# First token tile rebuilt: tanh gates for three tiles ahead of step 0, its first product in plain fp32, and a later weight split

## The edit

- Tile 0 has buffers of its own for gates and state (`gate_first`, `hid_first`), laid where layer 2's first buffers are later. Its `up1` is one matmul per factor pair on raw fp32 weights and unsplit state, in place of three fp32r ones.
- The gates of tiles 0, 1 and 2 are made by `Tanh` and one affine step on ACT, and DVE's reciprocals for them are gone. All six tanhs and tile 1's affine steps stand ahead of step 0; so do the loads of those gates.
- Tile 1's scans move from steps 5 and 6 to steps 3 and 4, and `x1_round(1)` and `x1_rest(1)` from step 7 to step 5. `x1_round` itself is unchanged: it waits for `up1_done` to reach 8.
- The first weight matrix is split only once tile 0 has used it raw; three pieces of the second are rounded ahead of step 0, and POOL makes every rest. The order of loads changes with it.
- Outside tile 0, `r_sb` has one buffer in place of two. Four matmuls whose result is not used stand ahead of the first product.

```diff
...
@@ -17,6 +17,10 @@
 LAG_DOWN1, LAG_UP2, LAG_DOWN2 = 2, 10, 12
 LAG_RELU = LAG_UP2 + 1
+
+EARLY_GATES = 3
+
+AHEAD = 4
...
+
+        with nc.sbuf_tensor("r_odd", [P, GC, TOK], F32) as r_odd:
+            pass
         g2 = [sb(f"g2_{p}", [P, 2, GC, TOK], F32R) for p in ("hi", "lo")]
+        with nc.sbuf_tensor("hid_first", [P, KD, TOK], F32) as hid_first, nc.sbuf_tensor("gate_first", [P, KD, TOK], F32) as gate_first:
+            pass
         x2 = [sb(f"x2_{p}", [P, KD, TOK], F32R) for p in ("hi", "lo")]
         lin_sb = sb("lin_sb", [P, GC, TOK])
         p_sb = sb("p_sb", [P, 2, GC, TOK])
         q_sb = sb("q_sb", [P, 2, GC, TOK])
-        r_sb = sb("r_sb", [P, 2, GC, TOK])
+        r_sb = sb("r_sb", [P, GC, TOK])
         relu_sb = sb("relu_sb", [P, GC, TOK])
         gate_sb = sb("gate_sb", [P, KD, TOK])
         hid_sb = sb("hid_sb", [P, KD, TOK])
         y_sb = sb("y_sb", [P, KD, TOK])
-        coef = sb("coef", [P, 13])
+        coef = sb("coef", [P, 17])
         a_coef = [coef[:, i:i + 1] for i in range(4)]
         b0_abs, b1 = coef[:, 4:5], coef[:, 5:6]
         lb = coef[:, 6:8]
         lb_one = coef[:, 8:10]
         carry = coef[:, 10:12]
         q_one = coef[:, 12:13]
+        lb_mid, lb_half = coef[:, 13:15], coef[:, 15:17]
         h1 = ctx.enter_context(nc.psum_tensor("h1", [P, GC, TOK], F32))
         y1 = ctx.enter_context(nc.psum_tensor("y1", [P, KD, TOK], F32))
...
+        def r_of(n):
+            return r_odd if n < STEPS and n % 2 else r_sb
+
+        def hid_of(t):
+            return hid_sb if t else hid_first
+
+        def gate_of(t, k):
+
+            return (gate_first if t == 0 else y_sb if t == 2 else gate_sb)[:, k, 0:width(t)]
+
+        def scan_step(t):
+
+            return 3 if t == 1 else 5
...
-        use_lag = [0, LAG_DOWN1, LAG_UP2, LAG_DOWN2]
-        pieces = sorted(((w, q) for w in range(4) for q in range(WQ)),
-                        key=lambda p: (use_lag[p[0]] + p[1] * STEPS // WQ, p))
-
...
+        split_lag = [STEPS, LAG_DOWN1 + 1, LAG_UP2, LAG_DOWN2]
+        load_lag = [0, LAG_DOWN1, LAG_UP2, LAG_DOWN2]
+        both = [(w, q) for w in range(4) for q in range(WQ)]
+        pieces = sorted(both, key=lambda p: (split_lag[p[0]] + p[1] * STEPS // WQ, p))
+
+        SPLIT_AT = {0: (2,), 1: (3,), 2: (4,), 8: (5,), 9: (6,), 10: (7, 8), 11: (9,), 12: (10, 11), 13: (12,), 14: (13,), 15: (14,), 16: (15,)}
+        loads = [pieces.index(p) for p in sorted(both, key=lambda p: (load_lag[p[0]] + p[1] * STEPS // WQ, p))]
...
-            eng.dma_start(gate_sb[:, k, 0:width(t)], cols_of(t, f_cols)[:, k, :]).then_inc(f_loaded[k], 16)
+            done = {0: f0_loaded, 2: f2_loaded}.get(t, f_loaded)
+            eng.dma_start(gate_of(t, k), cols_of(t, f_cols)[:, k, :]).then_inc(done[k], 16)
+
+        def x0_in(eng, k):
+            eng.dma_start(hid_first[:, k, 0:HEAD], cols_of(0, x_cols)[:, k, :]).then_inc(x0_loaded[k], 16)
...
-                need(sp, x1lo_ready, t)
-                if t:
-                    sp.wait_ge(carried, t + 1)
+                if t > 1:
+                    sp.wait_ge(x1lo_ready, t - 1)
+                    sp.wait_ge(carried, t - 1)
                 sp.dma_start(hid_sb[:, :, 0:width(t)], cols_of(t, x_cols)).then_inc(x_loaded, 16)
-            load_f(0, 0)
+            gate_in(sp, 0, 0)
             sp.dma_start(coef[:, 0:8], coefs).then_inc(coef_in, 16)
-            load_x(0)
-            for c in range(2, len(pieces) // 2):
-                load_piece(sp, c)
-            for k in range(KD):
-                load_f(1, k)
+            x0_in(sp, 0)
+            load_piece(sp, loads[0])
+            gate_in(sp, 1, 0)
+            load_piece(sp, loads[1])
+            gate_in(sp, 2, 0)
+            load_piece(sp, loads[2])
             load_x(1)
-            for c in range(len(pieces) // 2, len(pieces)):
+            for c in loads[3:]:
                 load_piece(sp, c)
...
-                    split_wait(pe, pieces.index((w, n * WQ // STEPS)))
+                    pe.wait_ge(w_lo, pieces.index((w, n * WQ // STEPS)) + 1)
+
+            def up1_first(n):
+                pe.wait_ge(w_loaded[pieces.index((0, n * WQ // STEPS))], 16)
+                if n == 0:
+                    pe.wait_ge(scanned, KD)
+                need(pe, num_done, n - 1)
+                for c in range(GC):
+                    cols = slice((GC * n + c) * P, (GC * n + c + 1) * P)
+                    for k in range(KD):
+                        last = nc.tensor.matmul(h1_of(n)[:, c, 0:HEAD], win[0][2][:, k, cols], hid_first[:, k, 0:HEAD],
+                                                start=k == 0, stop=k == KD - 1)
+                last.then_inc(up1_done, 1)
             def up1(n):
                 t, s = divmod(n, STEPS)
-                weight_wait(0, n)
+                if t == 0:
+                    up1_first(n)
+                    return
+                weight_wait(0, n - STEPS)
                 if s == 0:
-                    pe.wait_ge(x1lo_ready, t + 1)
+                    pe.wait_ge(x1lo_ready, t)
                 need(pe, num_done, n - 1 if n <= STEPS else n)
                 up(h1_of(n), win[0][:2], x1, s, width(t)).then_inc(up1_done, 1)
...
+            pe.wait_ge(w_loaded[pieces.index((0, 0))], 16)
+            for _ in range(AHEAD):
+                nc.tensor.matmul(y2[:, 0, :], win[0][2][:, 0, 0:P], win[0][2][:, 0, 0:TOK], start=True, stop=True)
...
         def _(act):
-            act.preload_act_table_set("natural_log_exp_and_others")
+            act.preload_act_table_set("exp_and_others")
             gate_in(act, 0, 1)
-            for c in range(2):
-                load_piece(act, c)
+            x0_in(act, 1)
+            for t in (1, 2):
+                gate_in(act, t, 1)
+
+            def tanh_gate(t, k):
+                act.wait_ge((f0_loaded, f_loaded, f2_loaded)[t][k], 16)
+                g = gate_of(t, k)
+                act.activation(g, g, ACT.Tanh, scale=0.5).then_inc(gate_tanh, 1)
             def exp_gate(t, k):
-                act.wait_ge(f_loaded[k], 16 * (t + 1))
-                g = gate_sb[:, k, 0:width(t)]
+                act.wait_ge(f_loaded[k], 16 * (t - 1))
+                g = gate_of(t, k)
                 act.activation(g, g, ACT.Exp, scale=-1.0).then_inc(gate_exp, 1)
-                act.wait_ge(gate_exp, KD * t + k + 1)
+                act.wait_ge(gate_exp, KD * (t - EARLY_GATES) + k + 1)
                 act.activation(g, g, ACT.Identity, bias=1.0).then_inc(gate_plus1, 1)
             def affine_gate(t, k):
-                act.wait_ge(gate_recip, 2 * (KD * t + k + 1))
-                g = gate_sb[:, k, 0:width(t)]
-                act.activation(g, g, ACT.Identity, scale=lb_one[:, k:k + 1], bias=lb[:, k:k + 1]).then_inc(gate_ready, 1)
+
+                if t < EARLY_GATES:
+                    act.wait_ge(gate_tanh, KD * t + k + 1)
+                    scale, bias = lb_half, lb_mid
+                else:
+                    act.wait_ge(gate_recip, 2 * (KD * (t - EARLY_GATES) + k + 1))
+                    scale, bias = lb_one, lb
+                g = gate_of(t, k)
+                act.activation(g, g, ACT.Identity, scale=scale[:, k:k + 1], bias=bias[:, k:k + 1]).then_inc(gate_ready, 1)
             def x1_round(t):
                 act.wait_ge(scanned, KD * (t + 1))
@@ -353,28 +411,28 @@
                 act.activation(q_sb[:, n % 2, :, 0:wide(n)], h, ACT.Abs, scale=b1).then_inc(abs_done, 1)
             def reciprocal(n):
-                q, r = (z[:, n % 2, :, 0:wide(n)] for z in (q_sb, r_sb))
+                q, r = q_sb[:, n % 2, :, 0:wide(n)], r_of(n)[:, :, 0:wide(n)]
                 act.wait_ge(signed_done, n + 1)
                 act.activation(q, q, ACT.Abs).then_inc(q_done, 1)
                 act.wait_ge(q_done, n + 1)
-                g1lo_wait(act, n - 2)
+                g1lo_wait(act, n - 2 if n <= STEPS else n - 1)
                 act.activation(r, q, ACT.Ln, bias=q_one).then_inc(ln_done, 1)
                 act.wait_ge(ln_done, n + 1)
                 act.activation(r, r, ACT.Exp, scale=-1.0).then_inc(recip_done, 1)
             for k in range(KD):
-                exp_gate(0, k)
-            round_piece(0)
+                tanh_gate(0, k)
             act.wait_ge(coef_ready, 1)
             for k in range(KD):
                 affine_gate(0, k)
-                if k == 0:
-                    round_piece(1)
+            for t in (1, 2):
+                for k in range(KD):
+                    tanh_gate(t, k)
+            act.preload_act_table_set("natural_log_exp_and_others")
+            for c in range(3):
+                round_piece(c)
             for k in range(KD):
-                act.wait_ge(scanned, k + 1)
-                act.activation(x1[0][:, k, 0:HEAD], hid_sb[:, k, 0:HEAD], ACT.Copy).then_inc(x1hi_first[k], 1)
-            for c in range(2, EARLY.stop + 1):
-                round_piece(c)
+                affine_gate(1, k)
             for n in range(GROUPS + LAG_DOWN2 + STEPS):
```

(133 more changed lines are left out.)

## What the kernel has to compute

```python
# attention part: a gated running state over S = 6080 tokens, D = 256
f = lower_bound + (1 - lower_bound) * sigmoid(f_logit)
h[t] = f[t] * h[t-1] + (1 - f[t]) * x[t]          # x1 = all h[t]
# layer 1, w_in [256, 2048], w_out [2048, 256]
h = x1 @ w_in
P = a0 + a1*h + a2*h**2 + a3*h**3
Q = 1 + |b0|*|h| + |b1|*h**2
x2 = (P / (Q + 1e-6)) @ w_out
# layer 2, weights of the same shapes
out = relu(x2 @ w_in2)**2 @ w_out2
```

## Where the time went without the edit

| | |
|---|---|
| time, median of 3 | 1123.85 us (1123.44 to 1125.42) |
| profiled execution | 1124.51 us, span 1122.7 us |
| PE busy | 1060.4 us (94%) |
| DVE busy | 977.5 us (87%) |
| ACT busy | 886.5 us (79%) |
| POOL busy | 246.4 us (22%) |
| DMA | 27.83 MB, mean 25 GB/s |

### One profiled run, no edit

How to read it: one execution, slowest core, us unless ns; L and a number is a source line. 1 busy time by engine, 2 the same in 40 slices (tenths; PEclk the granted TensorE clock), 3 DMA queues, 4 the chain that set the end, 5 groups by cost and what they waited for, 6 DMA issues and landing times.

```text
span 1122.7 us, 12086 instructions
## 1 busy us (share of the span) xinstructions
PE 1060.4 (94%) x4608; PEld 876.0 (78%) x4608; DVE 977.5 (87%) x818; ACT 886.5 (79%) x894; POOL 246.4 (22%) x108
## 2 busy tenths in 40 slices
PE   3756999999999999999999999999999999999998
PEld 2545787888888888888888888888888888888876
DVE  7998899899899999899899989989989989878622
ACT  6766888878878888888888788888878887787654
POOL 1323332212122121212122121212122121212000
PEclk9888999999999999999999999999999999999999
DMA  9100000001000001001001000000000000000000
GB/s 319 51 19 19 1 17 22 17 10 29 20 9 29 20 10 29 1 20 38 1 20 35 4 19 20 19 19 19 20 20 19 19 20 1 1 19 1 1 19 19
DMA packets 16600, 27.83 MB, mean 25 GB/s; under 512 B 1184, under 2 KB 6048, under 8 KB 16544
## 3 DMA queue, kind: packets, MB, share of 16 engines
q1 hardware_dynamic: 15856, 25.80, 7.3%
q10 hardware_dynamic: 688, 1.28, 0.3%
HBM read 20.84 MB, written 6.23 MB: 24 GB/s over the span
## 4 chain that ended last, share of the span: by engine, by line
PE 70%; DVE 19%; issue 5%; ACT 5%; DMA 0%; DVEq 0%; ACTq 0%
PE h L216 36%; PE y L216 35%; DVE p_sb L451 3%; DVE lin_sb L448 3%; DVE g_hi L458 3%; DVE gate_sb L417 2%; DVE q_sb L460 2%; DVE p_sb L467 2%; DVE g_lo L469 2%; ACT q_sb L353 1%; ACT lin_sb L351 1%; ACT relu_sb L341 1%; DVE x_lo L441 1%; ACT relu_sb L345 1%; DVE relu_sb L464 0%
## 5 line engine op out<-in xcount | busy, mean ns | idle before, releaser
L550 POOL TENSOR_TENSOR g_lo<-relu_sb,g_hi 128x1024 fp32r<-128x1024 f32 (+1 forms) x85 | 203.4, 2393 | 717.1 <-ACT q_sb L353 697.7
L216 PE MATMUL h<-x_hi,win_hi 128*128 128x512 f32 (+1 forms) x768 | 302.5, 394 | 35.6 <-DVE x_lo L491 16.5
L216 PE MATMUL y<-g_hi,wout_hi 128*128 128x512 f32 (+1 forms) x768 | 302.6, 394 | 23.6 <-POOL g_lo L543 14.3
L216 PE MATMUL h<-x_lo,win_hi 128*128 128x512 f32 (+1 forms) x768 | 300.7, 392 | 0.0
L216 PE MATMUL y<-g_hi,wout_lo 128*128 128x512 f32 (+1 forms) x768 | 300.7, 391 | 0.0
L216 PE MATMUL y<-g_lo,wout_hi 128*128 128x512 f32 (+1 forms) x768 | 300.6, 391 | 0.0
L216 PE MATMUL h<-x_hi,win_lo 128*128 128x512 f32 (+1 forms) x768 | 300.2, 391 | 0.0
L341 ACT ACTIVATE relu_sb<-h 128x1024 f32<-128x1024 f32 (+1 forms) x96 | 97.8, 1019 | 166.2 <-PE h L216 151.9
L216 PEld LDWEIGHTS h<-x_hi,win_hi 128*128 128x128 f32 x768 | 146.7, 191 | 67.4 <-issue 21.7
L216 PEld LDWEIGHTS y<-g_hi,wout_hi 128*128 128x128 f32 x768 | 146.0, 190 | 60.5 <-issue 16.4
L448 DVE TENSOR_TENSOR lin_sb<-lin_sb,h 128x1024 f32<-128x1024 f32 (+1 forms) x96 | 115.8, 1206 | 77.0 <-ACT q_sb L353 76.9
(11 more groups left out here) (40 smaller groups left out, 957.0 us busy)
## 6 DMA issues: line engine op xcount, KB each, us to landing
gate_sb<-f_logit_dram SPq DMA_DIRECT2D x22, 256.0 KB, 2.6
hid_sb<-x_dram SPq DMA_DIRECT2D x11, 512.0 KB, 3.7
out_dram<-y_sb SPq DMA_DIRECT2D x10, 512.0 KB, 2.8
wout_raw<-moe_w_out_dram SPq DMA_DIRECT2D x8, 512.0 KB, 10.3
win_raw<-moe_w_in_dram SPq DMA_DIRECT2D x6, 512.0 KB, 9.3
win_raw<-moe_w_in_dram ACTq DMA_DIRECT2D x2, 512.0 KB, 6.9
out_dram<-y_sb SPq DMA_DIRECT2D x2, 256.0 KB, 2.0
hid_sb<-x_dram SPq DMA_DIRECT2D x1, 448.0 KB, 7.1
```

Of the source, the lines that this page charges most:

```text
L216: last = nc.tensor.matmul(dst, w[wi], m[mi], start=start and i == 0, stop=stop and i == 2)
L550: nc.gpsimd.tensor_tensor(lo, act2, hi.bitcast(F32), ALU.subtract).then_inc(g2lo_done, 1)
```

## Forecast, written ahead of the run

A chain through DVE and ACT was taken to set the pace until PE works without gaps from about 135 us. Terms 1.6 + 8 - 1.5 - 3.7 - 1.8 = +2.6 us gave 1126.5 us, between 1119.0 and 1132.0.

## Measured

| | before | changed |
|---|---|---|
| time, median of 4 runs each | 1124.51 us (1123.44 to 1125.42) | 1138.3 us (1135.41 to 1139.11) |
| profiled execution, span | 1124.51 us, 1122.7 us | 1138.77 us, 1137.0 us |

The account below looks back on a forecast made before the run.

Parts of the forecast that it names:

- The direction: Whole kernel: slower by over 0.2% was given 0.43, within 0.2% 0.29, faster by over 0.2% 0.28.
- the largest term: Step 5: ACT waits for tile 0's eight products before rounding tile 1's state, so DVE stands still about 8 us.
- ACT starts 1.6 us later: Start: ACT waits for the seventh weight piece, landing near 20 us; first linear part at about 22.6 us against 20.96.
- PE would begin 4 us earlier: Start: PE could begin some 4 us earlier, since four reciprocal parts and the split of the state go.
- Three reciprocal parts fewer give 1.5 us back in tile 0: Tile 0: each 1.75 us part fills a hole of 1.14 us without it, so three give back only about 1.5 us.
- Tile 1's first product no longer waits for the split: 3.7 us back: Start of tile 1: its first product no longer follows the state's split; all of the 3.61 us gap goes, 3.7 in the sum.
- Two reciprocal parts fewer in tile 1 give 1.8 us: Tile 1: two reciprocal parts fewer on the chain give back about 1.8 us.

## Looking back

### Why the prediction was wrong

The direction was right, slower, and so were the mechanism and the size of the largest term. The sum was wrong: +2.6 us forecast, +13.8 measured, outside the range of 1119 to 1132. The terms beside the largest came out wrong by 11 us together, nearly all on the slow side: the start, the savings in tiles 0 and 1, and an end that the sum didn't have.

**The main cause of the measured outcome** is the rounding of tile 1's state, moved from step 7 to step 5 with its wait for all eight products of tile 0 still in front. ACT stood 9.10 us in it, and the reciprocal that DVE needs stood behind it. With that wait alone taken away the kernel took 1127.76 us in place of 1138.3, and its trace took 8.84 us from step 5 to step 6 in place of 16.90. So the wait is about 8 of the 13.8 us. The forecast had this term at 8 us of DVE standing still, and 7.9 were measured; the step grew from 8.35 to 16.90 us, 8.55. One part of the reasoning was short: the last product ended 8.2 us after the step began, not 6.9. The rest of the 10.5 us is mostly PE's clock. The two traces' spans are even 11.9 us apart. The one without the wait lacks two products partly at half clock, 1.4 us between steps 15 and 16 and 1.6 us behind step 95.

The steps that failed, by the trace of the changed kernel:

- *ACT starts 1.6 us later.* It was 3.6 us. The seventh piece was taken to land when the 6.1 MB up to it had moved, near 20 us. The rate was as assumed (313 GB/s over the first 20 us), but ACT could take the piece only at 22.22 us, when 7.07 MB had moved (318 GB/s), 0.9 MB more than the loads up to it. Other traffic moved beside it; how much of that was later loads isn't told apart here. With two pieces rounded ahead of step 0 in place of three, and tile 1's affine steps before them, ACT began at 20.33 us. The side remark that PE would begin 4 us earlier failed too: the state was ready at 10.43 us, but the four matmuls ahead held PE from 10.04 to 16.0 us, and its first product began at 15.86 against 16.51. That cost nothing, since ACT was later still.
- *Three reciprocal parts fewer give 1.5 us back in tile 0.* The parts gave about 1.2 us back (steps 1, 3 and 4 take 7.73, 7.73 and 7.72 us with neither part nor scan in them, the last two in the kernel with tile 1's scans put back, against 8.16, 8.16 and 8.09 before), but from step 1 to 5 the lag grew by 1.3 us. Two things were left out of the sum. The scans that moved into steps 3 and 4 cost about 0.7 us each there; step 6 gave 0.7 us back without its scan, and the saving of step 5 was hidden in the hole. And a weight split on POOL now falls beside DVE's quotient in step 2, which took 2.23 us in place of 1.15:

```profile
42.92 2.23 DVE L524 SCALAR_TENSOR_TENSOR g_hi<-p_sb,coef,r_odd 128x896 fp32r<-128x896 f32 x1
45.18 1.09 DVE L526 SCALAR_TENSOR_TENSOR q_sb<-q_sb,g_hi 128x896 f32<-128x896 f32 x1
```
```profile
41.82 2.39 POOL L585 TENSOR_TENSOR wout_lo<-wout_raw,wout_hi 128x1024 fp32r<-128x1024 f32 x1
```

- *Tile 1's first product no longer waits for the split: 3.7 us back.* The size held, 3.54 us between steps 7 and 8, but not all the gap went, as the forecast had it: it shrank by 2.4 us, to 1.17, and the other 1.1 us is DVE's part of the split, which left that step.
- *Two reciprocal parts fewer in tile 1 give 1.8 us.* This is the term that missed by most, 4.6 us. Steps 9 to 10 and 11 to 12 did get 1.6 and 1.1 us shorter, but 5.5 us came in on top, so that the lag grew by 2.8 us from step 8 to 17. Of them 1.1 and 1.5 us are products at half clock (steps 8 to 9 and 15 to 16), and 1.3, 1.0 and 0.65 us are DVE instructions held up beside weight splits (steps 12, 13 and 16). The splits of the first matrix had moved out of the start into these steps. Two in a row held up two DVE instructions, here the second of them, 3.31 us in place of 1.23:

```profile
145.30 2.05 DVE L524 SCALAR_TENSOR_TENSOR g_hi<-p_sb,coef,r_sb 128x1024 fp32r<-128x1024 f32 x1
147.38 3.31 DVE L526 SCALAR_TENSOR_TENSOR q_sb<-q_sb,g_hi 128x1024 f32<-128x1024 f32 x1
```
```profile
143.85 5.76 POOL L585 TENSOR_TENSOR win_lo<-win_raw,win_hi 128x1024 fp32r<-128x1024 f32 x2
```

  Split one by one in a kernel with the other costs removed, that step was 0.9 us shorter.
- *Not in the sum at all: the single place of the reciprocal.* In the steady part it costs nothing, since `g_lo` has read it before the next Ln is due (by 3.1 us in the kernel before, 503.83 to 506.95 us). At the last step no product of PE hides the order Ln after `g_lo`, and the end comes 2.1 us later (81.93 against 79.83 us behind step 95).

By place in the trace, the terms are 3.6 (start), +8.55 (the wait), +0.6 (other steps of tile 0), -3.54 (step 7 to 8), +2.8 (tile 1) and +2.2 (from step 17 to the end), 14.2 us; the spans differ by 14.3. Three small edits undo most of it: no wait, one piece less to round ahead of step 0, and two places for the reciprocal gave 1123.64 us, ratio to the kernel before 0.9988 (0.9973 to 1.0002). So even then the rebuilt start wins nothing that can be measured. Much of what it saves on DVE (18 us of busy time) lay where DVE had time to spare: a reciprocal part of 1.75 us in tile 0 stood in a hole of 1.14 us, and its removal shortened a step by 0.4.

What stays open is when the clock falls. The half-clock product between steps 15 and 16 stood in the changed kernel's trace and in that of the kernel with one weight split per step, and in no other. The one behind step 95 stood in the traces of the kernel before, of the changed kernel and of all with two places for the reciprocal, and not in those with one of the other edits alone. It isn't only a matter of the edit: ten executions of the kernel without the wait took from 1125.8 to 1131.9 us, at a mean granted clock of 0.986 down to 0.979. No run here tells what decides it.

### What to carry to other kernels

When a step of work is moved earlier in an in-order engine's program, look at each wait in front of it and ask whether it still guards anything; here one that guarded a buffer no longer read cost about 8 of 14 us, and everything queued behind it paid. Work taken off a busy engine is worth only what it takes beyond the idle time around it, so price it by the length of the step with and without it, and ask what the work that takes its place will stand beside. A buffer that is halved because the steady part doesn't need it has to be looked at again at the last step, where nothing covers it. And before a difference of a few us is given to an edit, look where in the trace it lies: here up to 3 us of some differences were PE's clock.

### What the runs showed of the hardware

**GpSimd and VectorE hold each other up, an instruction at a time.** POOL's split of a weight piece ran from 41.82 to 44.21 us; DVE's quotient, with two operands in SBUF, had its turn at 42.92 and ended at 45.15, 0.94 us after POOL. The instruction just before it, at 41.86 us, with `h` as an operand, which lies in PSUM, kept its 1.14 us beside POOL. Two splits in a row took 5.76 us in place of the 4.74 of another pair, with a DVE instruction between them that held the second one up. The Trainium skill, SBUF — State Buffer, section "SBUF: two separate sides", says that a GpSimd instruction and a DVE instruction with two SBUF inputs take turns on a shared port pair, an exclusive lock held for the whole instruction. By that rule the quotient waits for the split's end and then takes its own time. Both places in the trace agree nearly: the instructions of 2.23 and 3.31 us ended 0.94 and 1.08 us after POOL's, against 1.15 and 1.23 us that they take alone.

**A plain fp32 product costs nearly four fp32r ones.** At full clock four products of 128x128 by 128x448 took 3.17 us and eight in a row 6.18, so four more cost 3.01 us, 0.75 each; fp32r ones of the same size begin 0.20 us apart. The trace shows each fp32 product as two records. The Trainium skill, FP8 and Floating Point Precision, section "TensorE Precision Notes", states four passes through the array for true fp32. The measured ratio of 3.7 is close to that; no run here shows the passes.

**The same short pause ended at half clock in one trace and at full clock in another.** After 2.26 us without work, up to 182.17 us, PE's first matmuls in the changed kernel began 0.43 us apart in place of 0.23. The granted clock was 0.72 from 182 to 188 us, that is 1.2 GHz for part of it and 2.4 for the rest. The kernel without the wait had a pause of 2.27 us there, and a granted clock of 1.00. In a third kernel, the one with one weight split per step, PE began at 0.23 us apart after 2.26 us and fell to 0.43 apart from the sixth matmul on. The changed kernel's matmuls, then the window of the kernel without the wait:

```profile
182.17 0.79 PE L242 MATMUL h<-x_hi,win_hi 128*128 128x512 f32 x1 [2.26 <-DVE x_lo L501]
182.76 0.63 PE L242 MATMUL h<-x_lo,win_hi 128*128 128x512 f32 x1
183.19 0.63 PE L242 MATMUL h<-x_hi,win_lo 128*128 128x512 f32 x1
```
```profile
171.00:177.00 6.00, 3.73 (x18) 2.99 (x17) 5.93 (x5) 5.94 (x8) 1.34 (x1) 1.00 0.01 3
```
